# Attention in front of two expert layers: a prefix and a product tree on GpSimd, two buffers for a, preparation begun earlier

### What does this kernel compute?

```python
def _attn_ref(q, k, v, a_re, a_im):              # 4 batches, 8 heads, 768 steps, 48 wide
    mag = np.sqrt(a_re * a_re + a_im * a_im)
    scale = np.minimum(mag, 0.999) / (mag + 1e-06)
    a_re_n, a_im_n = (a_re * scale, a_im * scale)
    for t in range(S):
        ar, ai = (a_re_n[:, :, t, :, None], a_im_n[:, :, t, :, None])
        new_re = ar * S_re - ai * S_im
        new_im = ar * S_im + ai * S_re
        S_re, S_im = (new_re + np.einsum('bhd,bhe->bhde', k[:, :, t], v[:, :, t]), new_im)
        y[:, :, t] = np.einsum('bhd,bhde->bhe', q[:, :, t], S_re)
...
x = moe(attention)    # (x @ w_in), a rational function, @ w_out
return moe2(x)        # 8 experts of two matmuls with ReLU, weighted by balanced gates
```

### What was edited?

The inclusive prefix over the segments (five distances of a complex product, and a shifted copy) goes from DVE to GpSimd, with the copy that feeds it from PSUM going to ACT. The products of the decays over 4, 8, ... 128 steps go from DVE to GpSimd too; the product over 2 steps stays on DVE. The factors a get a second buffer (`a_odd`) for the odd units, so that loads of a are issued one unit earlier. The preparation of unit u+2 takes its first two steps inside unit u, and the order in which the preparation is woven in differs. TensorE transposes the segments' products before the decays and not after them.

```diff
-WEAVE_NATURAL = (2, 1, 1, 2, 2, 4, 5, 6, 2, 3, 2, 1)
+WEAVE_NATURAL = (1, 1, 3, 2, 8, 1, 2, 1, 1, 1, 4, 3, 1)
+WEAVE_AHEAD = (0, 0, 0, 0, 0, 0, 0, 0, 0, 0, 0, 0, 0, 1, 0, 1)
...
-def woven(main, *others):
+def woven(main, *others, ahead=None):
...
+        for _ in range(WEAVE_AHEAD[k] if ahead and k < len(WEAVE_AHEAD) else 0):
+            next(ahead)
...
+        a_odd = sb(st, "a_odd", [P, 2 * NAT])
...
+            return (a_odd[:, :] if u % 2 else entry[:, 0:2 * NAT]).rearrange("p (c n) -> p c n", c=2)
...
             def natural(u):                          # TensorE
-                for _ in range(9):
-                    yield
+                for _ in range(16):
+                    yield
+                pe.wait_ge(V.sem, V.at("group_products", u))
...
+                yield
                 pe.wait_ge(A.sem, A.at("decay_twice", u))
...
-                pe.wait_ge(V.sem, V.at("group_products", u))
...
-                pe.wait_ge(V.sem, V.at("before_segment", u))
+                yield
+                yield
+                pe.wait_ge(G.sem, G.at("before_segment", u))
...
             for u in range(NU):
-                woven(unit(u), (tail(u - 1) if u else iter(()), WEAVE_TAIL), (natural(u + 1) if u + 1 < NU else iter(()), LATER + WEAVE_NATURAL))
+                ending = (tail(u - 1) if u else iter(()), WEAVE_TAIL)
+                if u + 1 < NU:
+                    woven(unit(u), ending, (preparing[u + 1], LATER + WEAVE_NATURAL), ahead=preparing[u + 2] if u + 2 < NU else None)
+                else:
+                    woven(unit(u), ending)
...
             def natural(u):                          # VectorE
...
-                ve.wait_ge(T.sem, T.at("segments", u))
-                copy(X0[:, :, :, :].rearrange("p c h s -> p (c h s)"), bank[7][0:HD, 0:2 * P])
-                settle()
-                x = X0
-                for dist in DIST:
-                    cmul(x[:, :, :, dist:], x[:, :, :, 0:NSEG - dist], both(x[:, 0, :, dist:]), both(x[:, 1, :, dist:]),
-                         tk1[:, :, :, dist:], tk2[:, :, :, dist:])
-                    yield
-                copy(EX[:, :, :, 1:].rearrange("p c h s -> p (c h) s"),
-                     x[:, :, :, 0:NSEG - 1].rearrange("p c h s -> p (c h) s"), "before_segment", u)
-                yield
+                for _ in range(len(DIST) + 1):
+                    yield
...
+                if half == 0 and size > 2:
+                    ve.wait_ge(G.sem, G.at("totals", u, size))
...
-            def totals(u):
-                for size in (2, 4, 8, 16, 32, 64):
...
-                    if li == 1 and half == 1:
-                        totals(u)
...
             def natural(u):                          # ScalarE
-                ac.wait_ge(L_a.sem, L_a.at("a", u))
+                ac.wait_ge(L_a[u % 2].sem, L_a[u % 2].at("a", u))
...
+                    ac.wait_ge(V.sem, V.at("k_turned", u - 1, 1))
...
+                ac.wait_ge(T.sem, T.at("segments", u))
+                if u:
+                    ac.wait_ge(G.sem, G.at("before_segment", u - 1))
+                copy(X0[:, :, :, :].rearrange("p c h s -> p (c h s)"), bank[7][0:HD, 0:2 * P], "segments_out", u)
+                yield
                 if u:
                     ac.wait_ge(V.sem, V.at("scaled", u - 1, 1, 2))
+                    ac.wait_ge(G.sem, G.at("totals", u - 1, 4))
...
         def gpsimd_attention():
...
+            def totals(u):
+                po.wait_ge(V.sem, V.at("totals", u, 2))
+                for size in (2, 4, 8, 16, 32, 64):
+                    tl = tot[size].rearrange("p (n u) -> p n u", u=2)
+                    tt(tot[2 * size] if size < 64 else DEC[:, u % 2, :], tl[:, :, 0], tl[:, :, 1], ALU.mult, "totals", u, 2 * size)
+                    settle()
+
+            for u in range(NU):
+                if u:
+                    totals(u - 1)
+                po.wait_ge(A.sem, A.at("segments_out", u))
+                for dist in DIST:
+                    x, y = X0[:, :, :, 0:NSEG - dist], X0[:, :, :, dist:]
+                    t1, t2 = tk1[:, :, :, dist:], tk2[:, :, :, dist:]
+                    tt(t1, x, both(y[:, 0]), ALU.mult)
+                    tt(t2, x[:, ::-1], both(y[:, 1]), ALU.mult)
+                    settle()
+                    tt(y[:, 0], t1[:, 0], t2[:, 0], ALU.subtract)
+                    tt(y[:, 1], t1[:, 1], t2[:, 1], ALU.add)
+                    settle()
...
+            totals(NU - 1)
...
+            load_a(1)
             sp.wait_ge(V.sem, V.at("k_turned", 0, 1))
-            load_a(1)
+            load_a(2)
...
+                if u + 3 < NU:
+                    load_a(u + 3)
                 if u + 2 < NU:
-                    load_a(u + 2)
```

More of the change, by code:

```diff
@@ L112, in build @@
     T, V, A, G = count("tensor_done"), count("vector_done"), count("scalar_done"), count("gpsimd_done")
-    L_const, L_a, L_qk, L_v = (count(n, 16) for n in ("consts_loaded", "a_loaded", "q_and_k_loaded", "v_loaded"))
+    L_const, L_qk, L_v = (count(n, 16) for n in ("consts_loaded", "q_and_k_loaded", "v_loaded"))
+    L_a = [count(f"a{i}_loaded", 16) for i in range(2)]
     L_x = count("x_stored", 16)
@@ L197, in build @@
     for dst, key in ((entry[:, 0:NAT], "a_re"), (entry[:, NAT:2 * NAT], "a_im")):
-        sp.dma_start(dst, io[key][0, 0:HU].rearrange("h (g t) d -> (h g) (t d)", t=SEG)).then_inc(L_a.sem, L_a.tick("a", 0))
+        sp.dma_start(dst, io[key][0, 0:HU].rearrange("h (g t) d -> (h g) (t d)", t=SEG)).then_inc(L_a[0].sem, L_a[0].tick("a", 0))
     for dst, src in ((ident[:, :], io["ident"]), (masks[:, :, :], io["masks"]),
@@ L215, in build @@
     with ExitStack() as st:
-        C = entry[:, 0:2 * NAT].rearrange("p (c n) -> p c n", c=2)
-        re, im = C[:, 0, :], C[:, 1, :]
         Q = entry[:, 2 * NAT:3 * NAT]
@@ L241, in build @@
         KP = QK[:, 2 * NAT:4 * NAT].rearrange("p (t c d) -> p t c d", c=2, d=HD)
-        Cg = C[:, :, :].rearrange("p c (g j d) -> p c g j d", g=NGRP, d=HD)
         tot, at = {2: MT[:, :].rearrange("p (n u) -> p n u", u=2)[:, :, 1]}, 0
@@ L265, in nat, with rotation @@
             return x.rearrange("p (t d) -> p t d", d=HD)
+        def rotation(u):
+            return (a_odd[:, :] if u % 2 else entry[:, 0:2 * NAT]).rearrange("p (c n) -> p c n", c=2)
         def four_steps(x, i):
@@ L346, in natural @@
             def natural(u):
-                for _ in range(9):
-                    yield
[L349 to L352, removed]
-                        yield
-                for _ in range(4):
+                for _ in range(16):
                     yield
@@ L361, in natural @@
                 yield
-                for _ in DIST:
-                    yield
-                pe.wait_ge(V.sem, V.at("before_segment", u))
+                pe.wait_ge(A.sem, A.at("decay_twice", u))
+                for i in range(6):
+                    turn(u, "decay", i)
+                    if i % 2:
+                        yield
+                yield
+                yield
+                pe.wait_ge(G.sem, G.at("before_segment", u))
                 pe.sem_inc(passed, 1)
@@ L449, in tail @@
                     yield
-            for _ in natural(0):
-                pass
+            preparing = [natural(u) for u in range(NU)]
+            for _ in preparing[0]:
+                pass
+            for _ in range(sum(WEAVE_AHEAD)):
+                next(preparing[1])
             for u in range(NU):
-                woven(unit(u), (tail(u - 1) if u else iter(()), WEAVE_TAIL), (natural(u + 1) if u + 1 < NU else iter(()), LATER + WEAVE_NATURAL))
+                ending = (tail(u - 1) if u else iter(()), WEAVE_TAIL)
[3 more added lines that the diff above has]
+                    woven(unit(u), ending)
             return tail(NU - 1)
@@ L478, in natural @@
             def natural(u):
+                C = rotation(u)
+                re, im = C[:, 0, :], C[:, 1, :]
+                Cg = C[:, :, :].rearrange("p c (g j d) -> p c g j d", g=NGRP, d=HD)
                 yield
@@ L542, in natural @@
                     ve.wait_ge(L_qk.sem, L_qk.at("q and k", u))
-                    rotation = C[:, :, cols].rearrange("p c (t d) -> p t c d", d=HD)
-                    tt(QP[:, ts], nat(Q)[:, ts].unsqueeze(2).broadcast_to([P, SEG // 2, 2, HD]), rotation, ALU.mult, "q_turned", u, part)
+                    turn_by = C[:, :, cols].rearrange("p c (t d) -> p t c d", d=HD)
+                    tt(QP[:, ts], nat(Q)[:, ts].unsqueeze(2).broadcast_to([P, SEG // 2, 2, HD]), turn_by, ALU.mult, "q_turned", u, part)
                     yield
-                    tt(KP[:, ts], nat(K[:, :])[:, ts].unsqueeze(2).broadcast_to([P, SEG // 2, 2, HD]), rotation, ALU.mult, "k_turned", u, part)
+                    tt(KP[:, ts], nat(K[:, :])[:, ts].unsqueeze(2).broadcast_to([P, SEG // 2, 2, HD]), turn_by, ALU.mult, "k_turned", u, part)
                     yield
             def update(u, half, size, li):
+                if half == 0 and size > 2:
```

(47 more changed lines are left out.)

### Where does the old version spend its time?

The page is one execution under the profiler, slowest core; times in us unless marked ns, Lnnn a source line. Parts: engine busy times, 40 slices in busy tenths (PEclk is TensorE's granted clock), DMA queues, the critical chain, the costliest instruction groups (busy, mean ns, idle before and its releaser), DMA issues.

```text
span 2776.0 us, 50004 instructions
## 1 busy us (share of the span) xinstructions
PE 2437.3 (88%) x22031; PEld 2156.0 (78%) x22031; DVE 1604.4 (58%) x2476; ACT 920.1 (33%) x1485; POOL 252.5 (9%) x199
## 2 busy tenths in 40 slices
PE   2366665656799999999999999999999999999999
PEld 1355555555678888689999999998999999999898
DVE  6999999899788888763344333333333333333333
ACT  3244433443489899721111111112111111111111
POOL 0000000000056656400000000000000000000000
PEclk8566665667799999999999999999999999999999
DMA  2012220221250000010000000000000000000001
GB/s 73 9 36 62 62 56 8 85 62 45 57 176 1 1 1 1 29 40 1 23 23 1 23 23 23 1 23 23 1 23 23 1 23 23 23 1 23 1 12 57
DMA packets 62280, 82.03 MB, mean 30 GB/s; under 512 B 27504, under 2 KB 44144, under 8 KB 62064
## 3 DMA queue, kind: packets, MB, share of 16 engines
q1 hardware_dynamic: 62064, 78.83, 9.0%
HBM read 64.67 MB, written 14.16 MB: 28 GB/s over the span
## 4 chain that ended last, share of the span: by engine, by line
PE 76%; DVE 16%; issue 4%; ACT 3%; DMA 1%; SPq 0%; POOL 0%; DVEq 0%; ACTq 0%
PE bank L867 23%; PE bank L869 23%; PE bank L868 23%; DVE W L459 5%; DVE KQ L459 3%; DVE entry L459 2%; ACT W L655 1%; PE bank L393 1%; DVE blk L591 1%; PE bank L342 1%; DVE TOT L459 1%; DMA entry<-in_a_im 1%; DVE QK L459 1%; PE bank L406 1%; PE bank L429 1%
## 5 line engine op out<-in xcount | busy, mean ns | idle before, releaser
L1238 ACT ACTIVATE Hh<-bank 128x512 fp32r<-128x512 f32 x384 | 230.3, 600 | 1307.1 <-PE bank L869 1307.1
L1186 DVE SCALAR_TENSOR_TENSOR Hl<-bank,Hh 128x512 fp32r<-128x512 f32 x384 | 265.6, 692 | 519.9 <-ACT Hh L1238 519.5
L867 PE MATMUL bank<-W2h,Hh 128*128 128x384 f32 x1536 | 514.3, 335 | 0.0
L869 PE MATMUL bank<-W2h,Hl 128*128 128x384 f32 x1536 | 514.1, 335 | 0.0
L868 PE MATMUL bank<-W2l,Hh 128*128 128x384 f32 x1536 | 513.6, 334 | 0.0
L1202 DVE SCALAR_TENSOR_TENSOR acc<-bank,Pw,acc 128x384 f32<-128x384 f32 x336 | 207.5, 618 | 412.7 <-PE bank L869 411.9
L869 PE MATMUL bank<-x_rest,W1l 128*128 128x512 f32 x960 | 374.8, 390 | 0.0
L868 PE MATMUL bank<-x_rest,W1h 128*128 128x512 f32 x960 | 374.6, 390 | 0.0
L867 PE MATMUL bank<-x_rest,W1h 128*128 128x512 f32 x960 | 373.8, 389 | 0.0
L867 PEld LDWEIGHTS bank<-W2h,Hh 128*128 128x128 f32 x1536 | 288.4, 188 | 3.1
L868 PEld LDWEIGHTS bank<-W2l,Hh 128*128 128x128 f32 x1536 | 288.3, 188 | 3.1
(11 more groups left out here) (159 smaller groups left out, 3618.0 us busy)
## 6 DMA issues: line engine op xcount, KB each, us to landing
entry<-in_moe_w SPq DMA_DIRECT2D x32, 768.0 KB, 5.6
x_rest<-x_store SPq DMA_DIRECT2D x10, 768.0 KB, 12.8
entry<-in_a_re SPq DMA_DIRECT2D x8, 576.0 KB, 7.1
entry<-in_a_im SPq DMA_DIRECT2D x8, 576.0 KB, 5.5
entry<-in_q SPq DMA_DIRECT2D x8, 576.0 KB, 6.8
K<-in_k SPq DMA_DIRECT2D x8, 576.0 KB, 8.3
Vs<-in_v SPq DMA_DIRECT2D x8, 576.0 KB, 6.6
x_store<-yh SPq DMA_DIRECT2D x16, 288.0 KB, 3.5
```

Of the source, the lines that this page charges most:

```text
L867: pe.matmul(out, ah, bh, start=first, stop=False)
L869: return pe.matmul(out, al, bh, start=False, stop=last)
L1186: ve.scalar_tensor_tensor(out=Hl[hb][:, f, :], in0=bank[f][:, :], scalar=0.0, in1=Hh[hb][:, f, :].bitcast(F32), op0=ALU.max, op1=ALU.subtr ...
L1238: ac.activation(Hh[hb][:, f, :], bank[f][:, :], ACT.Relu).then_inc(A.sem, A.tick("hidden_high", u, n, f))
```

### What were the times without the change?

| | before |
|---|---|
| time, median (lowest to highest) | 2776.75 us (2770.2 to 2776.87) |
| profiled execution: time / span | 2777.28 us / 2776.0 us |
| PE, DVE, ACT, POOL busy in the span | 88%, 58%, 33%, 9% |
| mean granted TensorE clock | 0.906 of full speed |
| chain of work that ended last, by engine | PE 76%, DVE 16%, issue 4%, ACT 3%, DMA 1% |

### What happened to the run time?

Change in run time: +0.29%.

| | before | after |
|---|---|---|
| time, median of 14 runs each (lowest to highest) | 2774.54 us (2770.09 to 2776.91) | 2781.60 us (2776.53 to 2788.95) |
| ratio, 95% interval | | 1.0029 (1.0021 to 1.0037) |
| profiled execution: time / span | 2777.28 / 2776.0 us | 2780.96 / 2779.7 us |
| DVE / POOL busy in the whole span | 1604.4 / 252.5 us | 1555.7 / 463.5 us |

The account below looks back on a forecast made before the run. The prediction took DVE to set the pace in attention, busy 73.4 and 74.6 of 80 us in two stretches. Its terms, -71 - 7 + 5 + 24 = -49 us, gave 2728 us, range 2702 to 2758.

Parts of the forecast that it names:

- Taking 9.7 us a unit off DVE, 71 us, plus 7 us from earlier loads of a: In attention, prefix (6.4 us) and totals (3.35 us) leave DVE's chain, saving 71 us; earlier loads cut DVE idling, 7 us.
- The first unit pays 5 us for the slower prefix: In the first unit nothing hides GpSimd's prefix, about 10 us with handovers; with the extra ACT hop it adds 5 us.
- In the other units the prefix hides behind five steps of scaling: In later units GpSimd's prefix, about 10 us with handovers, hides behind five block scalings at 1.75 us and more.
- DVE's waits on TensorE grow by 3 us a unit, 24 us: DVE has less to fill its waits on PE, already 14.7 us; they grow 3 us a unit, 24 us in all.
- The way named as the strongest to the other side: Prefix late every unit, TensorE and DVE waiting: 14 us exposed against 9.7 removed, 30 us more, 2807 us; slower's chance 0.06.

### Why was the prediction wrong?

The prediction was 2728 us (2702 to 2758), faster by 49 us; the measured time is 2781.6 us against 2774.5 us, slower by 7 us or 0.3%. The main cause: the work taken off DVE, with the earlier loads, is worth 63 us, but the new order of the preparation takes back 43 us of it as waits of DVE for TensorE, and GpSimd's arithmetic takes back another 27 us. "Order" stands here for the numbers of preparation steps after each step of a unit, the two steps taken a unit ahead, and TensorE's transposes of the segments' products ahead of those of the decays. The three numbers come from crossing the two causes: with GpSimd's arithmetic left out, the changed kernel took 62.8 us less than the kernel before in the old order and 20.1 us less in the new; with it, in the new order, 7.1 us more. The old order would not have saved the change: there it took 3.8 us more than the kernel before, since GpSimd's prefix is then waited for openly and its arithmetic costs 66.5 us.

1. *Taking 9.7 us a unit off DVE, 71 us, plus 7 us from earlier loads of a.* Too high: 63 us for 78. With the same arithmetic simply left out of the kernel before, 56 us went. What the earlier loads gave by themselves no run shows.
2. *The first unit pays 5 us for the slower prefix.* Right: DVE took up its result at 51.16 us instead of 47.26 us, 3.9 us later.
3. *In the other units the prefix hides behind five steps of scaling.* Right for the change as it was: in one unit five scalings stand over it and DVE takes up its result without a wait, and in the seven units this wait is 5.4 us in all. The estimate of 10 us for the prefix held only where DVE is idle, 10.5 us in the first unit against 5.8 us for the same distances on DVE; in a later unit, beside DVE's work, it took 16.3 us. Five scalings cover that only because DVE itself waits for TensorE among them: 18.4 us pass there until DVE takes up the result, and 13.7 us of them are DVE's own work. In the order of the kernel before there were two steps of scaling, 5 us, against 12.5 us of prefix and the handovers: DVE waited 62.2 us in seven units, 8.9 us in each, more than the 6.4 us of prefix removed. So the room for the prefix was bought by the new order.
4. *DVE's waits on TensorE grow by 3 us a unit, 24 us.* This is the step that failed. These waits before the scaling grew by 53 us, from 31 to 84 us, and the new order costs 43 us. The prediction derived the term from DVE having less to fill its waits with, and put the new order itself at nothing. With GpSimd's arithmetic left out in both, the waits are 28 us in the old order and 85 us in the new (75 to 690 us), and the kernel takes 62.8 us less than the kernel before in the old order but only 20.1 us less in the new. The order lets DVE run eight steps of preparation at once while TensorE idles 9 us, then lets DVE wait while TensorE does the tail and the decays' transposes. TensorE's own work did not grow: by its busy share from 100 to 600 us and the period of a unit, it is busy 51 to 52 us a unit in either order. Within the old numbers of steps, moving the transposes of the decays behind the segments' products alone cost 36 us. With the prefix put back on DVE in the new order, 40 us of work in seven units, the kernel took 2775.0 us, 21.6 us more than with none of the arithmetic and some 6 us less than with the prefix on GpSimd: DVE's busy time no longer set the pace there by its full length.
5. *Not in the sum at all: GpSimd slows DVE.* DVE's operations with both inputs in SBUF took 22 us longer in all. With the products of the decays over 4 to 128 steps put back on DVE, the kernel took about 7 us more, where their work on DVE is 27 us, and the scaling of q and k beside them took 1752 ns a piece again and not 2110 ns.

From the forecast of 49 us less to the 7 us more, 15 us are point 1, 19 us the new order beyond the 24 us of point 4, and 22 us GpSimd's arithmetic beyond the 5 us of point 2.

The way named as the strongest to the other side (the prefix arrives late in every unit, TensorE waits for it and DVE for TensorE) is what happens in the order of the kernel before, with 8.9 us and not 14 us. In the change itself it did not happen; the change is slower for other reasons.

Not shown: which part of the new order makes most of its 43 us, since the decays' transposes were put back only with the old numbers of steps; and how GpSimd's arithmetic in the new order divides between slowed DVE operations and late results. The profiled executions with and without it are 23.7 us apart, of which 5.7 us arise before the product over 2 steps of the first unit and 18.3 us in the seven units after it.

### What carries over to other kernels?

Before a serial chain is moved to a slower engine, count the independent work that the fixed order puts between its start and the first use of its result: the part of the new latency beyond that is paid in every round, whatever the busy shares say. Reordering to make that room is a change with a price of its own, 43 us here, so time it with the moved work left out. An engine that is 92% busy sets the pace only until waits replace its work; after that, work put back on it can cost less than its length, as the prefix did here.

### What did the runs show of the hardware?

GpSimd and DVE held each other up. POOL, then DVE, of the changed kernel:

```profile
253.84 2.77 POOL L795 TENSOR_TENSOR TOT<-MT 96x768 f32<-96x768 f32 x1 [38.50 <-DVE MT L470]
256.69 3.96 POOL L795 TENSOR_TENSOR TOT<-TOT 96x384 f32<-96x384 f32 x1
```

```profile
253.80 1.36 DVE L470 TENSOR_TENSOR W<-W 128x1152 f32<-128x1152 f32 x1
255.07 3.16 DVE L470 TENSOR_TENSOR KQ<-KQ,MT 96x1536 f32<-96x1536 f32 x1
258.16 0.57 DVE L591 COPY_PREDICATED blk<-masks,bank 128x384 f32<-128x384 int32 x1
```

The scaling on DVE, 1.75 us alone, started at 255.07 and ended at 258.23 us, 1.62 us after GpSimd's operation ended at 256.61 us, as if it had stood until then. GpSimd's operation seems to have stood as well: its last 1.45 us lie behind DVE's product, which ended at 255.16 us. In the last unit the DVE operation beside it ended 0.9 us after GpSimd's start and not 1.3 us, and GpSimd's operation took 2.38 us and not 2.77 us. GpSimd's next operation, with half the elements, took 3.96 us. Operations with an input in PSUM kept their time: the masked copy 577 ns (575 ns before), the addition to the states from PSUM 350 ns. The Trainium skill, SBUF — State Buffer, section "Who interferes with whom", says that a DVE instruction with two SBUF inputs contends with a GpSimd instruction that reads SBUF, and that one with at most one SBUF input does not, outside the two-port modes. The trace after agrees: the scaling has both inputs in SBUF and took 3.16 us here instead of 1.75 us, the masked copy has one there and kept its time.
